# The end of each threshold search: counting found tokens by sums per partition, with rooms kept as a row

**Trace summary.** The page is one execution under the profiler, slowest core; times in us unless marked ns, Lnnn a source line. Parts: engine busy times, 40 slices in busy tenths (PEclk is TensorE's granted clock), DMA queues, the critical chain, the costliest instruction groups (busy, mean ns, idle before and its releaser), DMA issues.

```text
span 1045.1 us, 21908 instructions
## 1 busy us (share of the span) xinstructions
PE 903.1 (86%) x7354; PEld 736.6 (70%) x7355; DVE 670.7 (64%) x1963; ACT 307.3 (29%) x629; POOL 290.3 (28%) x393
## 2 busy tenths in 40 slices
PE   5899899933599999999998733898989898988988
PEld 3787788733488888888887622777777777777977
DVE  5767475756466666666666668677777777774540
ACT  2554444613422222222221202223232323234331
POOL 5843333202011221111111205060606060606231
PEclk9999999965899999999999855799999999999999
DMA  9696757662301111111110105232323232336210
GB/s 199 104 183 114 160 103 159 161 173 96 106 22 46 46 40 47 44 40 40 40 40 30 36 5 190 83 127 97 129 101 123 103 121 104 120 107 209 79 62 30
DMA packets 46144, 99.80 MB, mean 95 GB/s; under 512 B 7264, under 2 KB 19600, under 8 KB 45952
## 3 DMA queue, kind: packets, MB, share of 16 engines
q1 hardware_dynamic: 27344, 61.64, 20.8%
q0 software_dynamic: 8048, 26.30, 8.4%
q10 hardware_dynamic: 10688, 11.01, 5.1%
HBM read 79.33 MB, written 19.61 MB: 95 GB/s over the span
## 4 chain that ended last, share of the span: by engine, by line
PE 68%; DVE 18%; POOL 4%; issue 4%; ACT 3%; DMA 2%; ACTq 0%; DVEq 0%; SPq 0%; POOLq 0%
PE bank L816 26%; PE bank L965 11%; PE bank L979 8%; PE bank L726 4%; PE bank L707 3%; POOL slot_hot L672 3%; PE bank L915 2%; DVE w_low L1745 2%; PE bank L744 2%; PE bank L767 2%; PE bank L840 2%; PE bank L716 2%; DVE xl L1749 1%; DMA q_eye<-in_q 1%; ACT xh L1109 1%
## 5 line engine op out<-in xcount | busy, mean ns | idle before, releaser
L672 POOL TENSOR_SCALAR slot_hot<-iota_l,mlo 128x128 bf16<-128x128 f32 x96 | 72.0, 767 | 208.8 <-DVE mlo L1717 208.8
L1482 DVE SCALAR_TENSOR_TENSOR bank<-y,wg 128x512 f32<-128x512 f32 x192 | 126.7, 722 | 4.9 <-ACT y L1186 2.2
L965 PE MATMUL bank<-xh,w_high 128*128 128x384 f32 x256 | 94.2, 368 | 16.2 <-DVE hl L1735 9.0
L816 PE MATMUL bank<-w_high,xh 128*128 x200 | 84.1, 420 | 13.3 <-DVE gates L1464 10.6
L620 POOL DMA_INDIRECT y_rows<-y,sidx x24 | 24.0, 1001 | 230.5 <-DVE bank L1482 230.5
L965 PE MATMUL bank<-xl,w_high 128*128 128x384 f32 x256 | 88.1, 344 | 0.0
L965 PE MATMUL bank<-xh,w_low 128*128 128x384 f32 x256 | 88.0, 344 | 0.0
L1109 ACT ACTIVATE hh<-bank 128x512 fp32r<-128x512 f32 x48 | 26.1, 596 | 202.0 <-PE bank L840 202.0
L816 PE MATMUL bank<-w_high,hh 128*128 x192 | 78.7, 410 | 4.7 <-DVE hl L1471 4.7
L979 PE MATMUL bank<-w_high,hh 128*128 128x512 f32 x192 | 82.5, 430 | 0.0
L816 PE MATMUL bank<-w_low,xh 128*128 x200 | 81.5, 407 | 0.0
(11 more groups left out here) (315 smaller groups left out, 1930.5 us busy)
## 6 DMA issues: line engine op xcount, KB each, us to landing
w_landed<-in_moe_w SPq DMA_DIRECT2D x16, 2048.0 KB, 10.1
va<-in_v_win SPq DMA_DIRECT2D x16, 585.0 KB, 7.2
raw_w<-in_moe_w SPq DMA_DIRECT2D x4, 2048.0 KB, 12.2
k_raw<-in_k SPq DMA_DIRECT2D x16, 384.0 KB, 9.7
q_eye<-in_q ACTq DMA_DIRECT2D x16, 384.0 KB, 7.5
x_rows<-x ACTq DMA_DIRECT2D x12, 384.0 KB, 11.8
wg<-in_moe_w_gate SPq DMA_DIRECT2D x1, 2048.0 KB, 28.9
x_rows<-x SPq DMA_DIRECT2D x4, 387.0 KB, 9.2
```

The source lines that it names most:

```text
L672: last = g.tensor_scalar(slot_hot[:, j, :], iota_l[:, :], mlo[:, j:j + 1], None, ALU.is_equal)
L816: last_mm[0] = mm(ps, lhs[a][:, c, :], rhs[b](c), start=c == 0 and t == 0, stop=c == n - 1 and t == 2)
L965: last = mm(bank[fc % 2][:, 0:CAP], w[:, q % 2, c, f], a[:, c, :], start=c == 0 and t == 0, stop=c == KC - 1 and t == 2)
L1482: stt(bank[6 + e % 2][:, :], y[:, 0:DM], 1.0, wg2[:, e, :], ALU.mult, ALU.mult, accum_out=y[:, DM + e:DM + e + 1]).then_inc(l2_out, 1)
```

**Old kernel.**

| | us |
|---|---|
| time, median of 3 runs | 1042.62 (1041.0 to 1043.0) |
| the profiled execution's own time | 1046.9 |
| its span in the profile | 1045.1 |
| TensorE matmul busy in the span | 903.1 (86%) |
| VectorE busy in the span | 670.7 (64%) |
| TensorE waiting from 670 us to 920 us for the hidden rows' low parts (`hl`) | 7.6, in 10 waits |
| TensorE waiting in that stretch for comparisons (`ge`) | 3.7, in 10 waits |

**Computes.**

```python
cap = N // E                       # 3072 // 8 = 384
order = np.argsort(-flat)          # all (token, expert) logits, highest first
for idx in order:
    tok, e = (int(idx) // E, int(idx) % E)
    if assigned[tok] >= 0 or counts[e] >= cap:
        continue
    assigned[tok] = e
    counts[e] += 1
for e in range(E):
    mask = assigned == e
    h = np.maximum(x[mask] @ w1[e], 0.0)
    out[mask] = h @ w2[e]
```

**Modification.**

`find` makes, for each token, the one-hot of its expert where its logit is at least (and again: above) the threshold, and sums it over the 24 columns of each partition, expert innermost, which gives 16 numbers per partition. One matmul with a matrix of ones adds these over the partitions and gives every partition both counts of every expert. That replaces 24 + 2 matmuls (`count_found`, `spread_rows`) and the diagonals between them. The room of each expert is kept as a row in every partition (`room_rows`) and updated in `choose`: a chosen expert gets a very large room, any other loses the tokens above the threshold. The column `room`, which the search steps read, is taken from the row through a diagonal. `count_taken`, with 24 matmuls, and the three operations behind it are gone. The four places between projections at the search's end become two: step 8 now has four segments (one before `any_full`, three behind it), then `count_found` and three segments, then `rank_ties` and three segments. VectorE makes the low parts of two hidden blocks before `choose`, and one before `shut`.

```diff
@@ -60,7 +60,7 @@
 DOWNS = HEAD + 12
 LIST_AT, TURN_AT = 3, 5
 LOWS_AT = [[], [], [0], [1], [2], [3], [], [4]]
-SEGS = [2] * 12
+SEGS = [2] * 7 + [4, 3, 3]
 KSEARCH = 16
 LEAD = 6
 
@@ -222,7 +222,6 @@
         open8 = sc("open8", [P, E])
         shut8 = sc("shut8", [P, E])
         room = sc("room", [E, 1])
-        rtmp8 = sc("rtmp8", [E, 4])
         known = sc("known", [P, 1], I32)
         sign = sc("sign", [P, 1], I32)
         digit = sc("digit", [P, 1], I32)
@@ -235,17 +234,19 @@
         thn = sc("thn", [P, KSEARCH], I32)
         ge = sc("ge", [P, TC, KSEARCH], BF16)
         full = sc("full", [E, KSEARCH], BF16)
-        ge2 = sc("ge2", [P, TC, 2], BF16)
+        found_hot = sc("found_hot", [P, TC, 2 * E], BF16)
+        found_part = sc("found_part", [P, 2 * E], BF16)
         eqt = sc("eqt", [P, TC])
-        diag = sc("diag", [E, 3, E])
-        rows3 = sc("rows3", [P, 3, E])
+        room_rows = sc("room_rows", [P, E])
+        shut_flag = sc("shut_flag", [P, E])
+        room_diag = sc("room_diag", [E, E])
         shutting = sc("shutting", [P, E])
         m1 = sc("m1", [P, 1])
         slack = sc("slack", [P, E])
         rem = sc("rem", [P, 1])
         tied = sc("tied", [P, TC], BF16)
         tk = sc("tk", [P, TC])
-        tkb = sc("tkb", [P, TC], BF16)
+        over = sc("over", [P, TC])
         tinc = sc("tinc", [P, TC])
         second.close()
         below = sb("below", [P, 68 * 256 + 16])
@@ -390,8 +391,8 @@
         hidden_done, hhigh_done, hlow_done = sem("hidden_done"), sem("hhigh_done"), sem("hlow_done")
         out_done, out_copied = sem("out_done"), sem("out_copied")
         ge_ready, counted, full_ready, any_done = sem("ge_ready"), sem("counted"), sem("full_ready"), sem("any_done")
-        ge2_ready, counted2, diag_ready, rows_done = sem("ge2_ready"), sem("counted2"), sem("diag_ready"), sem("rows_done")
-        tied_ready, tie_ranked, take_ready, taken = sem("tied_ready"), sem("tie_ranked"), sem("take_ready"), sem("taken")
+        found_ready, found_counted = sem("found_ready"), sem("found_counted")
+        tied_ready, tie_ranked = sem("tied_ready"), sem("tie_ranked")
 
         def first_expert(chain, eq, tmp, index, cols, iota8, iota, onehot_out):
 
@@ -920,25 +921,13 @@
                 mm(bank[6][:, 0:KSEARCH], onesb[0:E, :], full[:, :], start=True, stop=True).then_inc(any_done, 1)
 
             def count_found(ph):
-                pe.wait_ge(ge2_ready, ph + 1)
-                for j in range(TC):
-                    last = mm(bank[7][0:E, 0:2], cb[:, j, :], ge2[:, j, :], start=j == 0, stop=j == TC - 1)
-                last.then_inc(counted2, 1)
-
-            def spread_rows(ph):
-                pe.wait_ge(diag_ready, ph + 1)
-                mm(bank[6][:, 0:3 * E], ones[0:E, :], diag[:, :, :].rearrange("p a e -> p (a e)"), start=True, stop=True).then_inc(rows_done, 1)
+                pe.wait_ge(found_ready, ph + 1)
+                mm(bank[6][:, 0:2 * E], onesb[:, :], found_part[:, :], start=True, stop=True).then_inc(found_counted, 1)
 
             def rank_ties(ph):
                 pe.wait_ge(tied_ready, ph + 1)
                 mm(bank[5][:, 0:TC], trim[:, :], tied[:, :], start=True, stop=True)
                 mm(bank[5][:, TC:2 * TC], onesb[:, :], tied[:, :], start=True, stop=True).then_inc(tie_ranked, 1)
-
-            def count_taken(ph):
-                pe.wait_ge(take_ready, ph + 1)
-                for j in range(TC):
-                    last = mm(bank[7][0:E, 0:1], cb[:, j, :], tkb[:, j:j + 1], start=j == 0, stop=j == TC - 1)
-                last.then_inc(taken, 1)
 
             def rank_mine(r):
                 pe.wait_ge(mine_ready, r + 1)
@@ -1029,14 +1018,8 @@
                     count_found(ph)
                 segments(SEGS[STEPS])
                 if ph < PH:
-                    spread_rows(ph)
+                    rank_ties(ph)
                 segments(SEGS[STEPS + 1])
-                if ph < PH:
-                    rank_ties(ph)
-                segments(SEGS[STEPS + 2])
-                if ph < PH:
-                    count_taken(ph)
-                segments(SEGS[STEPS + 3])
 
         @block.scalar
         def _(act):
@@ -1568,6 +1551,7 @@
             chain(vec.memset(open8[:, :], 1.0))
             chain(vec.memset(shut8[:, :], 0.0))
             chain(vec.memset(room[:, :], float(CAP)))
+            chain(vec.memset(room_rows[:, :], float(CAP)))
 
 
 
@@ -1642,28 +1626,29 @@
 
             def find(ph):
                 thf = known[:, 0:1].bitcast(F32)
-                ts(ge2[:, :, 0], smx[:, :], thf, None, ALU.is_ge)
-                ts(ge2[:, :, 1], smx[:, :], thf, None, ALU.is_gt).then_inc(ge2_ready, 1)
+                tops = smx[:, :].unsqueeze(2).to_broadcast([P, TC, E])
+                for n, op in enumerate((ALU.is_ge, ALU.is_gt)):
+                    chain(stt(found_hot[:, :, E * n:E * n + E], tops, thf, cb[:, :, :], op, ALU.mult))
+                with nc.allow_low_precision(reason="whole numbers up to 24"):
+                    red(found_part[:, :], found_hot[:, :, :].rearrange("p j e -> p e j"), AXX, ALU.add).then_inc(found_ready, 1)
                 ts(eqt[:, :], smx[:, :], thf, None, ALU.is_equal)
-                ts(diag[:, 2, :], ident[0:E, 0:E], room[:, 0:1], None, ALU.mult)
-                dve.wait_ge(counted2, ph + 1)
-                chain(vec.tensor_copy(rtmp8[:, 0:2], bank[7][0:E, 0:2]))
-                ts(diag[:, 1, :], ident[0:E, 0:E], rtmp8[:, 1:2], None, ALU.mult)
-                chain(ts(rtmp8[:, 2:3], rtmp8[:, 0:1], room[:, 0:1], None, ALU.is_ge))
-                ts(diag[:, 0, :], ident[0:E, 0:E], rtmp8[:, 2:3], None, ALU.mult).then_inc(diag_ready, 1)
+                ts(over[:, :], smx[:, :], thf, None, ALU.is_gt)
 
             def choose(ph):
-                dve.wait_ge(rows_done, ph + 1)
-                chain(vec.tensor_copy(rows3[:, :, :].rearrange("p a e -> p (a e)"), bank[6][:, 0:3 * E]))
-                tt(slack[:, :], rows3[:, 2, :], rows3[:, 1, :], ALU.subtract)
-                chain(stt(rows3[:, 0, :], rows3[:, 0, :], -8.0, iota_e8[:, 0, :], ALU.mult, ALU.add))
-                chain(red(m1[:, :], rows3[:, 0, :], AXX, ALU.min))
+                dve.wait_ge(found_counted, ph + 1)
+                chain(tt(shut_flag[:, :], bank[6][:, 0:E], room_rows[:, :], ALU.is_ge))
+                chain(stt(shut_flag[:, :], shut_flag[:, :], -8.0, iota_e8[:, 0, :], ALU.mult, ALU.add))
+                chain(red(m1[:, :], shut_flag[:, :], AXX, ALU.min))
                 stt(tied[:, :], ix[:, :], m1[:, 0:1], eqt[:, :], ALU.is_equal, ALU.mult).then_inc(tied_ready, 1)
+                vec.tensor_copy(eids[:, ph:ph + 1], m1[:, :]).then_inc(eid_ready, 1)
+                tt(slack[:, :], room_rows[:, :], bank[6][:, E:2 * E], ALU.subtract)
                 chain(ts(shutting[:, :], iota_e[:, 0, :], m1[:, 0:1], None, ALU.is_equal))
-                vec.tensor_copy(eids[:, ph:ph + 1], m1[:, :]).then_inc(eid_ready, 1)
-                chain(tt(slack[:, :], slack[:, :], shutting[:, :], ALU.mult))
-                chain(red(rem[:, :], slack[:, :], AXX, ALU.add))
-                chain(stt(tk[:, :], gone[:, :], 0.0, ge2[:, :, 1], ALU.is_equal, ALU.mult))
+                tt(shut_flag[:, :], slack[:, :], shutting[:, :], ALU.mult)
+                chain(stt(room_rows[:, :], shutting[:, :], 1e9, slack[:, :], ALU.mult, ALU.add))
+                chain(red(rem[:, :], shut_flag[:, :], AXX, ALU.add))
+                tt(room_diag[:, :], ident[0:E, 0:E], room_rows[0:E, :], ALU.mult)
+                chain(stt(tk[:, :], gone[:, :], 0.0, over[:, :], ALU.is_equal, ALU.mult))
+                chain(red(room[:, :], room_diag[:, :], AXX, ALU.add))
 
             def shut(ph, lows_until):
                 dve.wait_ge(tie_ranked, ph + 1)
@@ -1672,7 +1657,6 @@
                 chain(stt(tinc[:, :], tinc[:, :], rem[:, 0:1], tied[:, :], ALU.is_lt, ALU.mult))
 
                 chain(tt(tk[:, :], tk[:, :], tinc[:, :], ALU.add))
-                vec.tensor_copy(tkb[:, :], tk[:, :]).then_inc(take_ready, 1)
                 stt(given[:, :], ix[:, :], 1.0, tk[:, :], ALU.add, ALU.mult)
                 stt(gone[:, :], tk[:, :], 2.0 * E, gone[:, :], ALU.mult, ALU.add)
                 ts(shut8[:, :], shutting[:, :], -BIG, None, ALU.mult)
@@ -1681,11 +1665,6 @@
                 if 0 < ph < E + 1:
                     weight_lows(ph - 1, [W1U + W2U - 1])
                     lows_until(DOWNS + 8)
-                dve.wait_ge(taken, ph + 1)
-                chain(tt(room[:, :], room[:, :], bank[7][0:E, 0:1], ALU.subtract))
-
-                chain(ts(rtmp8[:, 3:4], room[:, :], 0.0, 1e9, ALU.is_le, ALU.mult))
-                chain(tt(room[:, :], room[:, :], rtmp8[:, 3:4], ALU.add))
                 if ph == PH - 1:
                     chain(tt(last8[:, :], open8[:, :], iota_e[:, 0, :], ALU.mult))
                     chain(red(lasti[:, :], last8[:, :], AXX, ALU.add))
@@ -1799,12 +1778,12 @@
                     find(ph)
                 if ours:
```

(4 more changed lines are left out.)

**Forecast.** TensorE was taken to bound six searches, round trips the first. Gains of 11 us in six and about 1.7 us in the first, 13 us at most, were cut to 12 for new waits: 1030.5 us, range 1027 to 1036.

**Effect.** New time over old: 0.9922, so faster.

The kernel after the change takes 1032.8 us, median of 18 runs (1030.5 to 1040.3); the kernel before, run beside it, 1041.0 us (1037.5 to 1046.7). The ratio is 0.9922, 95% interval 0.9901 to 0.9943: 8.1 us less, with an interval of 5.9 to 10.3 us. The change makes the kernel faster.

A forecast was written before the change was run, and what follows sets the result against it.

The forecast's parts named there:

- TensorE bounds six of the searches, and 1.75 us of it is removed per search: Six searches with projections: nearly full TensorE is the limit; dropping counting matmuls and row spreading frees about 1.75 us each.
- They end behind the three segments now put there, about 3.1 us, so they add no wait: Counting at a search's end: VectorE's two products (0.36 us each) and sum (0.55 us) hide behind three TensorE segments, 3.1 us.
- About 0.6 us of waiting behind the counting and 1.4 us at the next search's first segments, for low parts: TensorE's old 1.23 us low-part wait becomes about 0.6 us after counting and 1.4 us at the next search's first segments.
- Net I get 1.9 us per search, 11 us in six.: Six searches with projections: net gain after TensorE work removed and changed low-part waits, 1.9 us each, 11 us in all.
- About 1.7 us saved: First search, without projections and bound by round trips: one round trip, diagonals and room update leave, products come; 1.7 us saved.
- The strongest way to the other side: Search ends: two low parts ahead of choose make TensorE wait 2.4 us more per search, giving 1045 us; slower given 0.03.

**Why the prediction was right, and where its reasons were not.**

The change makes the kernel faster by 8.1 us (1041.0 to 1032.8 us). The prediction took 12 us off 1042.6 us and said 1030.5 us, with a range of 1027 to 1036 us and a chance of 0.93 for faster. Direction and range hold, and the size was half as large again as measured. That the time lies well inside the range is partly luck: the kernel before measured 1041.0 us this time, 1.6 us under the value that the prediction started from, and the gain did not come by the way that it named.

**Main cause.** In the end of each search VectorE works through one fixed order of search operations and low parts, and TensorE can go on with its segments into the next search only when VectorE has made the hidden low part that they need. With the change VectorE gets from the threshold to the mark (its first operation behind the search) in 10.54 us instead of 11.17 us: the wait of 0.24 us for the spread counts and three operations on the rooms are gone; the wait of 0.68 us for the count went too, but the new products and the sum fill its place. From the mark to the next search's first count it is 5.55 us instead of 6.22 us, 0.67 us less, because the low parts come earlier in the order and TensorE's last wait has four segments behind it, not six; the old kernel with the new order alone shows the same 5.55 us. That is 1.3 us in each of the five full searches; it is 1.3 us in the first, which is a bare chain of round trips, and 1.1 us in the second, where it is all ahead of the mark (11.65 to 10.53 us). Runs bear it out from both sides: one VectorE operation of 0.92 us more in each search's end made a search 0.91 us longer and the kernel 1040.2 us, while 24 small matmuls more on TensorE in the same end left a search at 50.7 us and the kernel at 1031.5 us.

**TensorE bounds six of the searches, and 1.75 us of it is removed per search.** Here TensorE was said to be the limit, and its small matmuls the gain. The matmuls were priced well: 0.77 us for 24 of them. But their time was not what was gained. Behind the last segments TensorE had 1.10 us of waiting for a low part; with 24 matmuls put back there it waited 0.42 us, and with the count of taken tokens back in its place a search was longer by 0.33 us, not by the 1.1 us that TensorE spent on it. The engine with the longest busy time, 86% of the span, was waiting for the one with 65% at the place that counted.

**"They end behind the three segments now put there, about 3.1 us, so they add no wait"**, said of the two products and the sum on VectorE. The first half is right: the sum ended at 862.7 us, and its matmul followed the segments at 863.43 us without a wait. The second does not follow, since they stand in VectorE's order ahead of the low parts. The low part of the end's fifth segment was ready 3.7 us behind the threshold, before and after alike; but TensorE now came to that segment after 2.7 us instead of 3.8 us, and the rest became the new wait of 1.04 us. They were also priced too low: the sum of 384 elements took 0.84 to 0.91 us, not 0.55 us, the two products 0.87 us together, not 0.72 us. From the threshold to the next large operation VectorE took 2.01 us after and 2.02 us before, so this part saved nothing on VectorE.

**About 0.6 us of waiting behind the counting and 1.4 us at the next search's first segments, for low parts.** It was 1.04 and 1.10 us, 2.1 us in all for 2.0 us forecast. The places and the kind of wait were right. That the first of them is not a loss was shown by moving one low part ahead of a weight's: it vanished, the next ones grew, and the kernel took 1031.4 us.

**"Net I get 1.9 us per search, 11 us in six."** This is the step that failed. It measured 1.3 us in a full search, 6.5 us in the five of them, and 1.1 us in the second search, which has projections only in its last steps. The terms named, 1.75 us of matmuls and 1.23 us of an old wait against 2.0 us of new ones, make 1.0 us, and 1.9 us was not their sum. It also left out an old wait of 0.29 us; with that and the measured waits it gives 1.75 + 1.52 - 2.14 = 1.1 us. Such a sum of TensorE's work and waits comes out about right whichever engine sets the pace, since the two fill its time; what work is worth, it does not tell. The sum along the path that does: VectorE to the mark 0.63 us less, mark to next count 0.67 us less.

**"About 1.7 us saved" in the first search.** 1.30 us (27.60 to 26.30 us): here the dearer sum and products stand bare in the chain. With the rooms' part undone it was 26.99 us, so the rooms brought 0.69 us and the counting 0.61 us.

**The strongest way to the other side** was that low parts made in the new order hold TensorE up so long that the gain is lost (1045 us). TensorE's waits for them did grow, from 1.52 to 2.14 us in a search's end, but the opposite holds: with the new places of the segments the order is needed. The old kernel with only the new order took 1038.8 us (a search 51.53 us instead of 52.00 us), the new kernel with the old order 1052.1 us, 11 us more than before. The three parts, added in this order and in five full searches together: the order 2.4 us (260.7 to 258.3), counting by sums with its new places 2.4 us (to 255.9), the rooms' row 1.8 us (to 254.2). Added in another order they would share the gain otherwise. No run separates the counting from the new places of the segments.

**What to carry to other kernels.**

When two engines feed each other in a fixed order, follow the last wait before a stage's end back through the engine that ends it, and add up that engine's operations and waits; work removed from the other engine is worth only what this path gets shorter, even if the other is the busier one. To tell which it is, add a known cost on one engine at a time: full price on one and none on the other names the path, at the places tried. And a new place for a dependency (segments, low parts) and the work that it hides have to be changed together: the new order alone gave 2.2 us, the rest of the change without it cost 11 us, and both together gave 8.1 us.

**What the hardware showed that was not expected.**

**A sum over elements that lie apart is dear.** The sum over 24 columns of 16 interleaved bf16 numbers (384 elements read, each 32 bytes behind the last) took 0.84 to 0.92 us, while a contiguous sum of 192 f32 elements takes 0.35 us. If the price went with the count from the contiguous one, doubling all of it would give 0.70 us at most. The Trainium skill, "VectorE: DVE Perf Modes", section "The perf-mode tier table (the rule you actually need)", says that a reduction has only the slowest of the engine's modes; that agrees with its not being cheap in bf16, but does not explain more than the doubling. The Trainium skill, "SBUF — State Buffer", section "Door 1: The DMA port swizzle", says that an access to a new 16-byte line costs extra, and here every element lies in another; this agrees with the price, but no run here separates the layout from the type.

**TensorE's clock came back at different times.** In the second search TensorE waits much, and its granted clock is at half (1.2 GHz) when the segments begin. In the profile of before it is full (2.4 GHz) again 38.5 us behind the first mark; in the other seven profiles after 33 to 35 us. Windows (columns as above) of the kernel before:

```profile
664.00:665.00 1.00, 1.00 (x5) 0.54 (x4) 0.00 (x0) 0.00 (x0) 0.00 (x0) 0.50 0.00 0
...
666.00:667.00 1.00, 1.00 (x18) 0.75 (x18) 0.25 (x2) 0.25 (x1) 0.00 (x0) 1.00 0.00 0
```

and of the kernel after:

```profile
654.00:655.00 1.00, 1.00 (x5) 0.80 (x3) 1.00 (x3) 0.00 (x0) 0.00 (x0) 0.50 0.00 0
655.00:656.00 1.00, 1.00 (x26) 0.74 (x25) 0.64 (x2) 0.49 (x1) 0.00 (x0) 0.92 0.00 0
```

The old kernel with only the new order of low parts runs the same up to the second search's last step, and yet its threshold there came 36.54 us behind the mark instead of 38.11 us in the profile of before, with the clock full again 33 us behind the mark. In the profile of the kernel after, where the clock is full after 34 us, the threshold came at 37.07 us. So 1.04 us of the 2.16 us between the second searches of before and after lies ahead of the threshold and goes with one execution's clock. The Trainium skill, "TensorE: Matmul & The Clock Gate", section "What's actually happening", says that the point at which the clock rises varies from run to run of the same kernel; the two programs that are alike up to there agree, with 38.5 us against 33 us. Each kernel has one profile here, so how often it comes late is not known. Single profiles should be compared stretch by stretch, beside the clock of each, and not by their spans.
